# Loads of half 2 placed one at a time between the pieces of W1

### What does this kernel compute?

```python
for t in range(S):
    kt, vt, rt, wt = (k[:, :, t], v[:, :, t], r[:, :, t], w[:, :, t])
    cur = np.einsum('bhd,bhe->bhde', u[None] * kt, vt)
    y[:, :, t] = np.einsum('bhd,bhde->bhe', rt, state + cur)
    state = wt[:, :, :, None] * state + np.einsum('bhd,bhe->bhde', kt, vt)
x = y.transpose(0, 2, 1, 3).reshape(3072, 384)
gate = 1.0 / (1.0 + np.exp(-(x @ w_gate)))        # w_gate, w_val: 384 x 1536
x = (gate * (x @ w_val)) @ w_out                  # w_out: 1536 x 384
h = x @ w_in                                      # w_in: 384 x 2048
g = np.where(h > 0.0, h, np.exp(np.minimum(h, 0.0)) - 1.0)
out = g @ w_out2                                  # w_out2: 2048 x 384
```

### What does the change do?

`load_half` is cut into single loads (`load_nat`), each with the one wait that guards its own third of `nat`, made ahead of the first of its two loads. For half 2 the six loads of w, r and k and the two of V are issued between pieces 10 and 26 of W1: w after pieces 10 and 11, V after 13 and 14, r after 18 and 19, k after 25 and 26. Before, the eight stood together between pieces 23 and 24. Loads of all other halves keep their places.

```diff
+            def load_nat(q, x, b):
+                n, hf = q // HALF, q % HALF
+                if q > 0 and b == 0:
+                    if x == 2:
+                        sp.wait_ge(s_att, count("a", q - 1, "Tk", 1))
+                    elif x == 0:
+                        sp.wait_ge(p_diag, 2 * q - 1)
+                    else:
+                        sp.wait_ge(p_shift, q)
+                dst = nat[:, x, b * PR:(b + 1) * PR, :].rearrange("p g (e d) -> p (g e) d", e=2)[:, :, 0:D]
+                sp.dma_start(dst, (r, k, w)[x][hf * U + b, :, n * P:(n + 1) * P, :].rearrange("h t d -> t h d")
+                             ).then_inc(nat_loaded[x], 16)
+
             def load_half(q):
-                n, hf = q // HALF, q % HALF
-
-                if q > 0:
-                    sp.wait_ge(s_att, count("a", q - 1, "Tk", 1))
-                    sp.wait_ge(p_diag, 2 * q - 1)
-                    sp.wait_ge(p_shift, q)
-                for x, src in ((2, w), (0, r), (1, k)):
+                for x in (2, 0, 1):
                     for b in range(U):
-                        dst = nat[:, x, b * PR:(b + 1) * PR, :].rearrange("p g (e d) -> p (g e) d", e=2)[:, :, 0:D]
-                        sp.dma_start(dst, src[hf * U + b, :, n * P:(n + 1) * P, :].rearrange("h t d -> t h d")
-                                     ).then_inc(nat_loaded[x], 16)
+                        load_nat(q, x, b)
...
-            def load_v(q):
+            def load_v(q, batches=range(U)):
...
-                for b in range(U):
+                for b in batches:
...
             move_y(0)
-            load_w1(NR1 + ONCE, 2 * N1 // 3)
-            load_half(2)
-            load_v(2)
-            load_w1(2 * N1 // 3, N1)
+
+            BETWEEN = {10: (2, 0), 11: (2, 1), 18: (0, 0), 19: (0, 1), 25: (1, 0), 26: (1, 1)}
+            for x in range(NR1 + ONCE, N1):
+                load_w1(x, x + 1)
+                if x in BETWEEN:
+                    load_nat(2, *BETWEEN[x])
+                elif x in (13, 14):
+                    load_v(2, [x - 13])
             load_shift(2)
             move_y(1)
```

### What did one profiled run look like?

How to read it: one execution, slowest core, us unless ns; L and a number is a source line. 1 busy time by engine, 2 the same in 40 slices (tenths; PEclk the granted TensorE clock), 3 DMA queues, 4 the chain that set the end, 5 groups by cost and what they waited for, 6 DMA issues and landing times.

```text
span 1112.5 us, 19887 instructions
## 1 busy us (share of the span) xinstructions
PE 1060.0 (95%) x8060; PEld 918.4 (83%) x8060; DVE 627.6 (56%) x908; ACT 479.5 (43%) x887; POOL 242.7 (22%) x254
## 2 busy tenths in 40 slices
PE   4777799999999999999999999999999999999998
PEld 3676788878878887878787888799899999999998
DVE  7785878686657857685768333454334343343433
ACT  2634344533444334434443333554545454454543
POOL 8231354343425342433344000000000000000000
PEclk7788899999999999999999999999999999999999
DMA  7636504224050405030500042110101010010000
GB/s 128 98 79 145 94 5 66 48 36 69 3 90 6 69 5 93 5 65 5 93 5 1 23 144 66 50 65 1 57 1 57 1 57 1 1 57 1 29 1 29
DMA packets 146650, 51.42 MB, mean 46 GB/s; under 512 B 116352, under 2 KB 144256, under 8 KB 146560
## 3 DMA queue, kind: packets, MB, share of 16 engines
q1 hardware_dynamic: 146560, 50.16, 22.3%
HBM read 39.52 MB, written 9.44 MB: 44 GB/s over the span
## 4 chain that ended last, share of the span: by engine, by line
PE 84%; DVE 6%; ACT 2%; issue 2%; SPq 2%; DMA 0%; POOL 0%; DVEq 0%; POOLq 0%; ACTq 0%
PE ps L667 25%; PE ps L701 18%; PE ps L693 17%; PE ps L677 12%; PE ps L610 5%; PE ps L595 3%; PE ps L630 2%; PE ps L637 2%; DVE RKW L891 1%; PE ps L616 1%; DVE A L942 1%; DVE WS L1024 1%; DVE hl L1003 1%; DVE work L1014 1%; PE ps L645 1%
## 5 line engine op out<-in xcount | busy, mean ns | idle before, releaser
L667 PE MATMUL ps<-xh,WS 128*128 128x512 f32 (+1 forms) x1008 | 254.4, 371 | 9.7 <-DVE work L1014 6.6
L722 ACT ACTIVATE hh<-work 128x512 fp32r<-128x512 f32 (+1 forms) x180 | 108.6, 603 | 281.3 <-DVE work L1014 199.3
L667 PEld LDWEIGHTS ps<-xh,WS 128*128 128x128 f32 x1008 | 172.9, 191 | 38.4 <-issue 8.5
L701 PE MATMUL ps<-WS,hh 128*128 128x384 f32 x768 | 195.6, 336 | 0.6 <-DVE hl L1003 0.6
L1003 DVE TENSOR_TENSOR hl<-work,hh 128x512 fp32r<-128x512 f32 (+1 forms) x180 | 128.0, 711 | 96.7 <-ACT hh L722 96.2
L677 PE MATMUL ps<-hh,WS 128*128 128x512 f32 (+1 forms) x504 | 162.9, 377 | 11.7 <-DVE hl L1003 11.6
L693 PE MATMUL ps<-xh,WS 128*128 128x512 f32 x576 | 161.5, 392 | 0.0
L1041 DVE SCALAR_TENSOR_TENSOR work<-work,ps 128x512 f32<-128x512 f32 x96 | 66.0, 688 | 165.4 <-ACT work L839 165.4
L524 POOL TENSOR_TENSOR RKW<-RKW,WL 128x256 f32<-128x256 f32 x144 | 121.7, 863 | 168.7 <-PE ps L610 136.6
L701 PEld LDWEIGHTS ps<-WS,hh 128*128 128x128 f32 x768 | 139.8, 188 | 8.1 <-DVE hl L1003 1.1
L667 PE MATMUL ps<-xl,WS 128*128 128x512 f32 (+1 forms) x504 | 133.6, 373 | 1.0 <-DVE xl L999 1.0
(11 more groups left out here) (71 smaller groups left out, 1211.1 us busy)
## 6 DMA issues: line engine op xcount, KB each, us to landing
nat<-in_w_dram SPq DMA_DIRECT2D x24, 192.0 KB, 3.8
nat<-in_r_dram SPq DMA_DIRECT2D x24, 192.0 KB, 4.9
nat<-in_k_dram SPq DMA_DIRECT2D x24, 192.0 KB, 5.2
V<-in_v_dram SPq DMA_DIRECT2D x24, 192.0 KB, 4.9
x_scratch<-work SPq DMA_DIRECT2D x12, 384.0 KB, 3.3
nat<-x_scratch SPq DMA_DIRECT2D x6, 768.0 KB, 6.1
out_dram<-A SPq DMA_DIRECT2D x5, 768.0 KB, 4.3
RKW<-in_moe_w_in_dram SPq DMA_DIRECT2D x16, 192.0 KB, 2.6
```

The costliest lines, as they stand in the source:

```text
L667: last = mm(ps[:, VAL if val else GATE, t], gate_w(a, val, j, c), xp[b][:, c, t], start=(i == 0 and c == 0), stop=(i == 2 and c == KC - 1))
L701: last = mm(ps[:, ACC2 + b, 0:HD], hp[ap][:, j % 2, b * P:(b + 1) * P], down2_w(wp, j), start=(j == 0 and i == 0), stop=(j == F2 - 1 and i ...
L722: return nc.scalar.activation(o, i, ACT.Copy)
```

### How fast was the old version?

| what | before |
|---|---|
| time, median of 3 runs | 1114.23 us (1113.88 to 1114.31) |
| profiled execution, its own time | 1114.2 us |
| its span | 1112.5 us |
| PE busy | 1060.0 us, 95% of the span |
| DVE busy | 627.6 us, 56% |
| ACT busy | 479.5 us, 43% |
| chain of waits, PE / DVE / issue / SyncE's queue | 84% / 6% / 2% / 2% |
| 60 to 100 us: PE busy, granted clock, DMA share | 28.78 us, 0.84, 0.54 |
| 100 to 140 us: PE busy, granted clock, DMA share | 32.75 us, 0.91, 0.54 |
| 140 to 180 us: PE busy, granted clock, DMA share | 34.75 us, 0.96, 0.35 |
| 180 to 220 us: PE busy, granted clock, DMA share | 39.02 us, 1.00, 0.10 |

### What did the forecast say?

SyncE's row of loads stalling W1 was taken to lie on the path that sets the end; 5.5 to 6 us felt by TensorE against 2.5 to 4 new, net about 3.5 off 1114.2: 1110.7 us, between 1107.8 and 1113.9.

### What happened to the run time?

The kernel now needs 0.68% less time.

| | before | after |
|---|---|---|
| time, median of 5 runs each | 1114.23 us (1113.88 to 1115.32) | 1107.08 us (1104.97 to 1108.63) |
| ratio after / before | | 0.9932, 95% interval 0.9916 to 0.9948 |
| span of the profiled execution | 1112.5 us | 1103.4 us |

The page of the changed kernel: TensorE, VectorE and ScalarE ran as many instructions as before (8060, 908 and 887), so no work went away. TensorE's busy time fell by 4.6 us, that of the other two by 1.1 us and less.

The account below looks back on a forecast made before the run.

Parts of the forecast that it names:

- The cause: First dense stage, 45 to 110 us: eight loads (8.1 us) after piece 23 outlast W1's four-buffer ring; ScalarE waits 6.20 us.
- The step that failed: V and r loads amid W1's pieces: half their 2.19 and 3.13 us arrives late at ScalarE, 2.5 to 4 us of waits.
- what TensorE felt: Before its next down projection TensorE stands 5.52 us; of 7.7 us of old ScalarE waits it felt 5.5 to 6.
- net of 3.5 us: Whole kernel: old waits removed less new short waits, taken as about 3.5 us off 1114.2 us.
- What was won stayed: Behind the first dense stage the loop has no absolute dates, so the gain lasts to the end.
- The guards of half 2's buffers: Waits for half 1's attention work, steps well ahead of pieces 18 and 25, should not hold W1's stream.
- The two w loads: On SyncE's queue they fall where it stood idle, waiting from 50.6 to 57.8 us.
- The other side: Delayed pieces 16 to 22 and the clock eat the gain, adding stalls: about 1115.5 us; within 0.2% 0.22, slower 0.08.

### Why the forecast had the right cause and half the size

**The cause: the row of eight loads dried up W1's ring.** This was right. Before, SyncE issued eight loads in a row between pieces 23 and 24 of W1. Piece 24's first issue began 8.3 us after the row did and took 1.31 us instead of 0.42, so the piece came 9.2 us later than it could. Without the row its issues would have ended near 84.7 us, and it would have landed 1.73 us later (the time from its last issue to ScalarE's use), near 86.4. ScalarE wanted it at 89.43, so the ring held a lead of about 3 us, and 9.2 less 3 is the 6.20 us that ScalarE waited. This lead is worked out from the wait itself, but a second kernel gives it again: with only the four loads of r and k put back in a row, piece 24 came 5.0 us late (3.2 us of row, and 1.7 us more for a long issue behind it), ScalarE waited 1.97 us for it, and the difference is 3.0 us. With the eight loads left in their row at an eighth of their data, piece 24 came 5.0 us late and ScalarE waited 1.17 us, a lead of 3.8 us. Before, pieces 25 and 26 added 1.10 and 0.38. The main cause of the 7.15 us is this stall: the step between two neighbouring hidden blocks across pieces 24 to 26 took 12.54 us with the row, 5.55 with the eight loads of half 2 spread, and 5.55 with those loads left out.

**The stall scales as the cause asks.** The gain in the step is the sum of ScalarE's waits less 0.7 us, the same in each kernel that has them; a shorter wait for VectorE behind them (1.52 us against 2.48 at the end of the step) is of that kind, but what makes up the 0.7 was not isolated:

| kernel | ScalarE's waits at pieces 24, 25, 26 | step | step less 5.55 | time |
|---|---|---|---|---|
| before, eight in a row | 6.20 + 1.10 + 0.38 = 7.68 us | 12.54 us | 6.99 us | 1114.14 us |
| r and k in a row, w and V spread | 1.97 + 1.13 + 0.50 = 3.60 us | 8.47 us | 2.92 us | 1110.86 us |
| eight in a row, one head each | 1.17 + 1.58 + 0.19 = 2.94 us | 7.81 us | 2.26 us | 1109.01 us |
| spread in four pairs | none | 5.56 us | 0.01 us | 1107.23 us |
| the eight loads left out | none | 5.55 us | 0 | 1106.13 us |

**The step that failed: 2.5 to 4 us of new short waits.** The forecast priced the spread loads with the durations that they had in the row, 2.19 us for the V pair and 3.13 for the r pair, and put half of that on the path. Spread out, the V pair took 0.87 us of SyncE's time and the r pair 1.98, together 2.85 us in place of 5.32. All eight took 4.6 us in place of 8.1: 0.42 to 0.44 us each but for one of 1.55. ScalarE's waits for DMA ahead of piece 24 grew from 0.82 + 0.78 = 1.60 to 1.01 + 0.35 + 0.35 + 0.48 + 0.63 = 2.82 us, so the new waits were 1.22 us and not 2.5 to 4. The one before at 66.67, and the first four after:

```profile
66.67 0.52 ACT L722 ACTIVATE WS<-work 128x384 fp32r<-128x384 f32 x1 [0.82 <-DMA work<-in_moe_w_val_dram]
```

```profile
65.46 0.53 ACT L731 ACTIVATE WS<-work 128x384 fp32r<-128x384 f32 x1 [1.01 <-DMA work<-in_moe_w_val_dram]
...
67.61 0.52 ACT L731 ACTIVATE WS<-work 128x384 fp32r<-128x384 f32 x1 [0.35 <-DMA work<-in_moe_w_out_dram]
...
72.59 0.52 ACT L731 ACTIVATE WS<-work 128x384 fp32r<-128x384 f32 x1 [0.35 <-DMA work<-in_moe_w_out_dram]
...
79.65 0.53 ACT L731 ACTIVATE WS<-work 128x384 fp32r<-128x384 f32 x1 [0.48 <-DMA work<-in_moe_w_out_dram]
```

`hh` is the rounded product of one hidden block, written by ScalarE; a step is the time from one such rounding to the next. From the first rounding of the layer's input to the last `hh` rounding ahead of piece 24 the changed kernel needed 43.72 us against 43.30, 0.42 more. The short waits were not simply taken up by other idle times: the two steps between `hh` lines that hold the waits at 72.59 and 79.65 grew by 0.29 and 0.41 us, nearly the waits' own length. The step with 1.01 + 0.35 us of waits in place of 0.82 became 0.32 us shorter; TensorE's granted clock in it was 0.98 (63.6 to 70.7 us), against 0.67 before (65.0 to 72.5 us), and that this hid the waits there is argued and not tested.

The 0.42 us must not be read as the price of the loads. The same stretch took 43.30 to 45.58 us in the six profiles, and 45.23 with the eight loads left out, where two operations of VectorE on `RKW` took 3.35 us together and not 2.19. What bears on the price is that ScalarE's waits in this stretch were 1.77 us with the loads left out, 1.05 less than in the changed kernel, and that the time was 1106.13 us against 1107.08, no clear difference. Both put the spread loads near 1 us.

**The second mis-sized term: what TensorE felt.** The forecast took one idle time of TensorE, 5.52 us, and called the gain 5.5 to 6. From the last matmuls ahead of the stalled down projection to its start it was 97.22 - 91.19 = 6.03 us before and 90.49 - 90.14 = 0.35 after, and the matmuls behind it ran slower before. TensorE's windows over the step, before and after (us, busy us and instructions of each engine, granted clock, DMA share, GB/s):

```profile
89.00:101.50 12.50, 6.86 (x80) 6.28 (x82) 3.93 (x9) 3.33 (x7) 1.22 (x3) 0.73 0.75 149
```

```profile
88.00:93.50 5.50, 5.24 (x82) 4.80 (x83) 4.62 (x9) 3.02 (x7) 2.10 (x3) 1.00 0.81 186
```

In this step the granted clock averaged 0.73, between the levels of 1.2 and 2.4 GHz, where TensorE had stood idle (0.58 from 97.0 to 101.5 us, right behind the idle time), and 1.00 where it had not. One matmul of the down projection on `hl` went from 0.41 to 0.28 us. The Trainium skill, page "TensorE: Matmul & The Clock Gate", section "What's actually happening", puts it thus: "the default state is throttled, and activity releases the throttle"; the trace agrees (0.73 against 1.00). The slower matmuls need no term of their own in the sum: with r and k alone put back in a row the granted clock over the step was 1.00, and waits and step differed there by the same 0.7 us. The number to read was the sum of ScalarE's waits, 7.68 us, less those 0.7, which only the runs gave.

The forecast's net of 3.5 us does not follow from its own terms alone: 5.5 to 6 less 2.5 to 4 is 1.5 to 3.5 us, and 7.7 less 2.5 to 4 is 3.7 to 5.2. With the measured terms, 6.99 us won in the step, 0.42 lost ahead of it and 0.35 won in the 21 us behind it make the 6.92 us by which the whole stretch of the first dense stage, from the first rounding of its input on, became shorter.

**What was won stayed.** This was right: from the stalled stage's end to the end of the execution the two kernels took 990.14 and 989.42 us. Whatever the split guards of the other halves' loads changed lies within this difference of 0.72 us; it was not tried alone.

**The guards of half 2's buffers** did not hold the stream, as forecast: every spread load began within 0.05 us of the issue ahead of it. The two w loads did fall where SyncE then stood idle, for 6.2 us, as forecast.

**The other side,** new stalls that eat the gain and end at about 1115.5 us, did not come about: the changed kernel's slowest run took 1108.63 us.

### What carries over to other kernels?

When a queue feeds a short ring, compare the longest stretch that the queue spends on other loads with the lead that the ring holds where it begins. Here the lead was 3 to 3.8 us; pairs of about 1.1 us cost nothing that the times show, and what held a piece up by 5.0 to 9.2 us did not fit inside it. To price a load in its new place, don't take its duration from a crowded row: the two V loads took 1.04 and 1.11 us of the issuing queue there and 0.43 and 0.44 us spread out, though one r load of the eight still took 1.55. A short wait of an engine that feeds the chain is not free either: two of 0.35 and 0.48 us lengthened their steps by 0.29 and 0.41. And what an emptied ring cost here was the sum of its reader's waits less 0.7 us, not the largest idle time of the engine behind it.

### What did the runs show that was not expected?

Most issues on SyncE's queue take 0.42 to 0.44 us, but now and then one takes 1 to 2.2 us, also where none of half 2's loads is under way: with the eight loads left out, one of a val piece took 1.90 us, in the kernel before another took 1.86. In that kernel four of them begin 7 to 11 us apart (73.91, 83.92, 91.16, 101.98 us; the second is the first of the r loads, 2.09 us).

```profile
73.91 1.86 SPq L382 DMA_DIRECT2D work<-in_moe_w_val_dram  x1
...
91.16 1.31 SPq L382 DMA_DIRECT2D work<-in_moe_w_gate_dram  x1
...
101.98 1.48 SPq L383 DMA_DIRECT2D work<-in_moe_w_gate_dram  x1
```

What causes them was not tried and stays open. The row of eight holds one of them with full loads (2.09 us) and with one-head loads (1.69 us) alike, so most of the 3.3 us between the two rows (8.1 and 4.83) goes with the data. A full load also makes the next issue longer: in the changed kernel the issue behind one took 0.58 us in six cases of eight, and 0.32 in the two where SyncE had stood idle in between. How it does so was not tried.

Data ahead in the queue cost little by themselves. From the end of piece 24's last issue to ScalarE's use it took 1.38 us behind eight one-head loads (192 KB in all), 1.80 behind the four full loads of r and k (768 KB) and 1.73 behind eight full ones (1,536 KB). The Trainium skill, page "DMA: Bandwidth & Descriptors", section "Queues, rings and completion order", says that each DMA engine consumes the descriptors of a ring in order. No run here tests that order by itself; the larger loads ahead go with at most 0.42 us, and twice the data did not make it more.

The same code does not take the same time in each execution: the first rounding of the layer's input stood between 42.70 and 45.71 us in the six profiles, and the stretch from there to the stalled step took 43.30 to 45.58. This scatter is as large as several of the differences looked for, and is why the step across pieces 24 to 26 settles more than the medians do.
